# Last expert of a routed two-stage MLP: three steps of up-products issued ahead, and the last four output projections ordered by token tile

## What was changed

It concerns the last expert alone (`beside is None`). TensorE issues the pairs of steps 9, 10 and 11 one behind the other, where it issued a projection after each of them; then it does the projections of steps 8 to 11 in units of one token tile of one step, in the order of the list in `last_ends`. Each tile's bank still gets every step once, and step 11 last. So that four steps can stand ready at once, the high and low parts of steps 8 to 11 go to the four buffers of `h_hi` and `h_lo` (`(g + 2) % 4`: steps 8 and 9 where they were, steps 10 and 11 in buffers 0 and 1), and ScalarE no longer waits for an earlier projection before it writes those of steps 10 and 11.

```diff
+        def project_tile(k, g, t):
+
+            x_hi, x_lo = h_hi[(g + 2) % 4], h_lo[(g + 2) % 4]
+            c = slice(t * P, (t + 1) * P)
+            pe.wait_ge(sm["ab_ready"], k * GT + g + 1)
+            for j, (w, x) in enumerate(((wo_hi, x_hi), (wo_lo, x_hi), (wo_hi, x_lo))):
+                last = pe.matmul(acc[t][:, 0:DM], x[:, c], w[:, g, :], start=False, stop=(g == GT - 1 and j == 2))
+            if g == GT - 1:
+                last.then_inc(sm["out_mm"], 1)
+
+        def last_ends(k):
+
+            for g, t in ((8, 0), (8, 1), (8, 2), (9, 0), (9, 1), (10, 0), (11, 0), (10, 1), (11, 1), (9, 2), (10, 2), (11, 2)):
+                project_tile(k, g, t)
...
             for g in range(GT):
+                if beside is None and g == 8:
+                    pair(k, 9)
+                    pair(k, 10)
+                    pair(k, 11)
+                    last_ends(k)
+                    break
                 if g < GT - 1:
                     pair(k, g + 1, pair_at.get(g + 1, {}))
...
             def ab_high(g):
+                to = h_hi[(g + 2) % 4] if beside is None and g >= 8 else ab_hi[g % 2]
                 act.wait_ge(sm["ab_done"], k * GT + g + 1)
-                at_least(act, sm["out_done"], k * (GT - 1) + g - 1)
+                if not (beside is None and g >= 10):
+                    at_least(act, sm["out_done"], k * (GT - 1) + g - 1)
                 if g < 2:
                     at_least(act, sm["out_mm"], T * k)
-                act.copy(ab_hi[g % 2][:, :], ab[g % 2][:, :]).then_inc(sm["ab_hi_ready"], 1)
+                act.copy(to[:, :], ab[g % 2][:, :]).then_inc(sm["ab_hi_ready"], 1)
...
             def rest_of(g):
 
+                of = (h_hi, h_lo, (g + 2) % 4) if beside is None and g >= 8 else (ab_hi, ab_lo, g % 2)
                 dve.wait_ge(sm["ab_hi_ready"], k * GT + g + 1)
-                dve.tensor_tensor(ab_lo[g % 2][:, :], ab[g % 2][:, :], f32(ab_hi[g % 2][:, :]), ALU.subtract
+                dve.tensor_tensor(of[1][of[2]][:, :], ab[g % 2][:, :], f32(of[0][of[2]][:, :]), ALU.subtract
                                   ).then_inc(sm["ab_ready"], 1)
```

## What the kernel has to compute

```python
def reference(**kw):
    attn_out = _attn_ref(...)                      # gated linear attention, B=4 H=8 S=768 D=40
    x = attn_out.transpose(0, 2, 1, 3).reshape(3072, 320)
    x = _moe_ref(x, w_gate, w1, w2)                # each of 8 experts takes 384 tokens
    return _moe2_ref(x, w_a, w_b, w_out)

def _moe_ref(x, w_gate, w1, w2):
    ...                                            # assigned[token]: by descending logit, 384 per expert
    for e in range(8):
        mask = assigned == e
        h = np.maximum(x[mask] @ w1[e], 0.0)       # 320 -> 1024
        out[mask] = h @ w2[e]                      # 1024 -> 320
    return out

def _moe2_ref(x, w_a, w_b, w_out):
    a = x @ w_a                                    # 320 -> 1536
    b = x @ w_b
    return (a * b @ w_out).astype(np.float32)      # 1536 -> 320
```

## The kernel as it stood

| | |
|---|---|
| median of three runs | 849.53 us |
| the profiled execution's own time | 850.96 us |
| its span in the trace | 849.2 us |
| TensorE matmul busy | 771.2 us (91%) |
| VectorE busy | 623.7 us (73%) |
| ScalarE busy | 288.2 us (34%) |
| GpSimd busy | 150.8 us (18%) |
| mean granted clock of TensorE | 0.962 of full speed |

### Its profile

How to read it: one execution, slowest core, us unless ns; L and a number is a source line. 1 busy time by engine, 2 the same in 40 slices (tenths; PEclk the granted TensorE clock), 3 DMA queues, 4 the chain that set the end, 5 groups by cost and what they waited for, 6 DMA issues and landing times.

```text
span 849.2 us, 16474 instructions
## 1 busy us (share of the span) xinstructions
PE 771.2 (91%) x5728; PEld 727.3 (86%) x5728; DVE 623.7 (73%) x1839; ACT 288.2 (34%) x522; POOL 150.8 (18%) x201
## 2 busy tenths in 40 slices
PE   0999999642899999999999999999999999999994
PEld 0999999531798989998998999899989999999994
DVE  7688888888788877797788778877877873463321
ACT  4344444402332522342234225322422342252221
POOL 6566666301000110011011001100110110011001
PEclk9999999855799999999999999999999999999998
DMA  3776678304202300230032004002300321030000
GB/s 110 238 226 210 213 214 256 102 0 135 72 24 80 105 24 2 69 92 23 0 113 70 0 18 142 24 0 68 91 24 0 93 86 45 29 92 24 1 1 24
DMA packets 51696, 66.63 MB, mean 78 GB/s; under 512 B 6448, under 2 KB 42304, under 8 KB 51648
## 3 DMA queue, kind: packets, MB, share of 16 engines
q1 hardware_dynamic: 37424, 50.31, 19.6%
q10 hardware_dynamic: 11856, 7.87, 3.1%
q0 software_dynamic: 2368, 7.88, 2.9%
HBM read 57.88 MB, written 8.16 MB: 78 GB/s over the span
## 4 chain that ended last, share of the span: by engine, by line
PE 53%; DVE 17%; DMA 4%; issue 2%; ACT 2%; SPq 1%; POOL 1%; DVEq 0%; ACTq 0%
PE acc L901 19%; PE psB L901 16%; PE psA L901 16%; DMA w_raw<-in_w_dram 4%; DVE ab L1456 2%; DVE w_lo L1375 2%; DVE ab_lo L1461 1%; DVE w_lo L1371 1%; DVE cmp L1200 1%; DVE at_slot L1351 1%; DVE w_hi L1373 1%; PE psT L993 1%; ACT a_sb L1174 1%; DVE x_lo L1401 1%; PE psT L1007 1%
## 5 line engine op out<-in xcount | busy, mean ns | idle before, releaser
L901 PE MATMUL psA<-x_hi,wa 128*128 128x384 f32 x480 | 133.9, 341 | 0.0
L901 PE MATMUL psB<-x_hi,wb 128*128 128x384 f32 x480 | 131.4, 337 | 0.0
L1456 DVE TENSOR_TENSOR ab<-a_sb,psB 128x384 f32<-128x384 f32 x96 | 52.9, 551 | 74.4 <-ACT a_sb L1174 67.7
L1174 ACT COPY a_sb<-psA 128x384 f32<-128x384 f32 x96 | 46.0, 479 | 174.4 <-PE psB L901 174.4
L869 POOL DMA_INDIRECT xg<-xs_dram,idx_g x24 | 26.1, 1087 | 438.4 <-DVE idx_g L1365 433.6
L901 PE MATMUL psB<-x_lo,wb 128*128 128x384 f32 x288 | 98.7, 343 | 0.0
L901 PE MATMUL psA<-x_lo,wa 128*128 128x384 f32 x288 | 97.3, 338 | 0.0
L901 PE MATMUL acc<-wo_hi,ab_hi 128*128 128x320 f32 x288 | 91.1, 316 | 1.0 <-DVE ab_lo L1461 1.0
L901 PE MATMUL acc<-wo_lo,ab_hi 128*128 128x320 f32 x288 | 90.4, 314 | 0.0
L901 PE MATMUL acc<-wo_hi,ab_lo 128*128 128x320 f32 x288 | 89.3, 310 | 0.0
L901 PEld LDWEIGHTS psB<-x_hi,wb 128*128 128x128 f32 x480 | 87.4, 188 | 0.0
(11 more groups left out here) (263 smaller groups left out, 1742.6 us busy)
## 6 DMA issues: line engine op xcount, KB each, us to landing
w_raw<-in_w_dram SPq DMA_DIRECT2D x32, 320.0 KB, 3.9
w_raw<-in_w_dram SPq DMA_DIRECT2D x32, 256.0 KB, 3.0
toks<-in_tok_dram SPq DMA_DIRECT2D x24, 324.0 KB, 3.3
qks<-in_qk_dram SPq DMA_DIRECT2D x48, 160.0 KB
w_raw<-in_w_dram SPq DMA_DIRECT2D x64, 64.0 KB, 3.2
gate<-in_tok_dram SPq DMA_DIRECT2D x6, 640.0 KB, 5.8
xs_dram<-y ACTq DMA_DIRECT2D x24, 160.0 KB, 3.3
qst<-in_qk_dram ACTq DMA_DIRECT2D x48, 60.0 KB
```

The source lines that it names most:

```text
L901: last = pe.matmul(ps, w, x, start=start, stop=stop)
L1174: act.copy(a_sb[g % 2][:, :], psA[g % 2][:, 0:CAP]).then_inc(sm["a_copied"], 1)
L1456: dve.tensor_tensor(ab[g % 2][:, :], a_sb[g % 2][:, :], psB[g % 2][:, 0:CAP], ALU.mult).then_inc(sm["ab_done"], 1)
```

## A guess before measuring

TensorE bounds the last expert until step 11's products, then a chain through step 11's parts, tile 0, its copy and three scatters. Two projections moved from ahead of those products gain 2.6 us: 847.0 us, range 846.4 to 848.0.

## Measured

Run time stayed within half a per cent, down by 0.3%.

The kernel after the change took 847.71 us (median of 13 runs, 846.14 to 850.41), the kernel before 850.29 us in the same number of runs (848.92 to 851.39). The ratio is 0.997, with a 95% interval of 0.9959 to 0.998: 2.58 us less by the medians, and by the interval between 1.7 and 3.5 us. The profiled execution took 850.41 us, its span is 848.7 us.

The account below looks back on a forecast made before the run.

Parts of the forecast that it names:

- Step 11's products and parts come sooner by two projections: Last expert: projections of steps 8 and 9 leave the place ahead of step 11's products, which end 2.6 us earlier.
- TensorE reaches step 11 of tile 0 without waiting: Last expert: six tile units, 2.6 us, bring TensorE there at 835.5; idle time of about 1.2 us is filled.
- Tile 0 is whole after six units and its own last one, ahead of the other tiles: Last expert's end: tile 0 whole at about 835.95, before at about 838.55; gain 2.6 us.
- The first scatter follows the first copy, not the second: Last expert's end: first scatter at 837.2, same distance behind first copy; if tied nearer the second copy, gain 2.1 us.
- The time that tiles 1 and 2 need ahead of their scatters: Last expert's end: copy of 0.43 us plus 0.77 us makes them ready at 838.05 and 839.35, both in time.
- Bubbles from a wait ahead of every unit: Last expert's tile units: twelve bubbles of some 0.3 us would delay tile 2 and eat the gain, 850.0 us.
- The level: Whole kernel: 847.0 us forecast, range 846.4 to 848.0; 50% for faster by more than 0.3%.

Follow-up runs that it names:

- the kernel with one projection fewer: Changed kernel with only step 9's projection moved behind the pair of step 11, step 8's again ahead of the pair of step 10: 848.50 us, ratio 0.9975.

## Looking back

### Why the prediction was right, and where two sizes in it were off

The main cause of the measured outcome: the chain that ends the kernel leads through tile 0 of the last expert's output, and the change made tile 0 whole 2.57 us sooner. The first copy starts 11.43 us behind the projection of step 7, where it was 14.00 us, and the last scatter 15.19 us behind it, where it was 17.75. The stretch was read from one trace of each kernel; two others repeat it to 0.01 us: 17.75 us with the old order of work put back, and 15.19 us in the changed kernel with only the second tile completed later. The whole kernel gained 2.58 us by the medians (850.29 to 847.71 us, ratio 0.997, interval 0.9959 to 0.998).

- **Step 11's products and parts come sooner by two projections: right.** The forecast took 1.32 us for each of the projections of steps 8 and 9 that leave the place ahead of step 11's products, 2.6 us in all. In the trace those products end 8.32 us behind step 7's projection, where it was 10.97 (835.54 - 824.57). With the projection of step 8 left in its old place the stretch from step 7's projection to the start of the last scatter was 16.44 us: 1.31 less than the 17.75 of before and 1.25 more than the 15.19 of the change.
- **TensorE reaches step 11 of tile 0 without waiting: right, but the margin was mis-sized.** The forecast had the end of step 11's low part 2.24 us behind its products, and TensorE through six held-back units (three matmuls each, 0.44 us) after 2.6 us: 0.35 us to spare. The trace has the low part's end 2.25 us behind the products, at 837.18, and TensorE's next weight load at 837.26: 0.08 us at most. The forecast counted the units from the end of the products (834.93), but the weights of the first of them were loaded from 834.60 on. TensorE's wait of 1.24 us is gone all the same. Tile 0's copy starts 2.57 us sooner where the products end 2.65 us sooner; most of the difference is that TensorE comes to that weight load 2.33 us behind the products, where it was 2.28 (837.82 - 835.54).
- **Tile 0 is whole after six units and its own last one, ahead of the other tiles: right, and worth half of the gain.** With the products of steps 9 to 11 issued ahead but the units in plain order of steps the stretch was 16.50 us (849.44 us for the whole kernel, ratio 0.9986). So 1.25 us come from filling TensorE's wait, and 1.31 us, three units, from completing tile 0 after seven units and not after ten. TensorE's total work and its end are the same in both. The order by tiles without the products ahead was not run, so this split holds for the two taken in that sequence.
- **The first scatter follows the first copy, not the second: right.** The prediction left open that it hung on something nearer the second copy, which would have given 2.1 us. After the change the first scatter starts at 839.25, and the second copy ends at 839.35: it cannot have waited for it.
- **The time that tiles 1 and 2 need ahead of their scatters: mis-sized.** The prediction gave each of them the 0.77 us that lie between the end of the first copy and the first scatter, and so made them ready at 838.05 and 839.35, about 0.4 us ahead of their turn. That 0.77 holds for the first scatter only. With tile 1 completed 0.88 us later than in the change the scatters still started 1.27 us apart and the stretch was still 15.19 us; tile 1's scatter started 0.29 us behind its copy's end. The step had no effect on the sum, as the tiles were in time by either figure, but it made the order of tiles look tighter than it is.
- **Bubbles from a wait ahead of every unit: the feared loss is not there.** The prediction priced it at twelve bubbles of 0.3 us, a size that no run shows. With the old order of work, but the new buffers and a wait ahead of each unit of three matmuls, the kernel took 850.43 us, ratio 0.9993 (0.998 to 1.0006) to the kernel before, and the stretch was 17.75 us, as before. In the changed kernel the units' matmuls start 0.14 to 0.15 us apart across the waits.
- **The level.** The forecast of 847.0 us stood on 849.53 us before; over more runs the kernel before was at 850.29. The difference, 2.5 us forecast and 2.58 measured by the medians, hits closer than the level does: 847.71 us lies 0.7 above the forecast, as the kernel before lay 0.76 above what the forecast stood on. The whole-kernel times alone, with 1.7 to 3.5 us by their interval, could not tell a gain of 2.6 us from one of 2.1; the stretch in the trace can.

### What to carry to other kernels

At the end of a kernel, follow what is finished first and not what the busiest engine does last: when outputs leave one by one at a fixed pace (here 1.27 us per scatter), the first output to be whole sets the end as long as the others are ready by their turn, and an order that completes it sooner gains even if the total work and its end stay where they are. Put the work that feeds a long chain of other engines (here 2.25 us of copy, multiply and split) ahead of work that nobody waits for, and hold back about as much of the latter as the chain is long; holding back less leaves the chain in charge, as the kernel with one projection fewer showed. A gain of 0.3% is read from a mark inside the trace, since the two profiled executions came to that mark 2.04 us apart, in code that was the same.

### What the runs showed of the hardware that I had not expected

GpSimd's indirect DMA had a longer lead where its queue had stood idle. Behind a wait of over 60 us the first scatter of the last expert started 0.77 to 0.78 us after its tile was copied, in all six traces; in the chain of waits of the changed kernel, 0.02 us of the queue's wait and then 0.73 us of issue stand between them (838.50 to 839.25). Behind 17 us of idle time it was no shorter: in the kernel before, an earlier expert's first copy ended at 302.65 and its scatter started at 303.50. With the second tile completed later, the second scatter started 0.29 us after its copy's end. The Trainium skill, Perfetto Trace Analysis, section DMA Instruction — SWDGE (GPSIMD), tells the sequencer's part, which takes and decodes an instruction, apart from the work of the cores that generate the descriptors, and has the sequencer free for the next instruction before the cores begin. The rows do not show that this overlap is what shortens the lead: that second scatter's copy ended at 837.05, and the scatter ahead had already ended at 837.03 (836.06 + 0.97), so nothing behind the copy ran beside it. What makes the lead longer after idle time stays open.

Executions of one kernel spread by 4 us (846.14 to 850.41 us after the change), more than the change is worth. In the six profiled executions the first transposes of gathered rows, which stand ahead of the experts, began between 206.8 and 210.7 us, though all six kernels are the same up to there; the end of step 7's projection, 616 to 618 us later, moved with them. What varies in that first part was not looked into.
